# An early token list for the first slot, 16-bit comparisons, and other places for measuring the weights, in an attention and mixture-of-experts kernel

**Profiler page.** One profiled execution on the slowest core, in us unless ns is written; L12 is line 12 of the kernel. 1 busy time (PEld: TensorE's weight loads), 2 busy tenths in 40 slices (PEclk: granted clock), 3 DMA queues, 4 the chain that ended last, 5 costly groups with the idle time before them and its releaser, 6 DMA issues.

```text
span 786.5 us, 21564 instructions
## 1 busy us (share of the span) xinstructions
PE 703.6 (89%) x7926; PEld 514.0 (65%) x7927; DVE 507.6 (65%) x913; ACT 308.0 (39%) x538; POOL 161.4 (21%) x218
## 2 busy tenths in 40 slices
PE   6899997705798989999999998698999999999998
PEld 5666665605556757777777776276777677777775
DVE  7767899994567776758484868565766562333332
ACT  3745678703233333324152435143353442222221
POOL 2556577211011011111011111042212000000000
PEclk9867798957989999999999999789999999999999
DMA  9923101604465574646565556537132210000001
GB/s 213 250 69 94 41 29 31 240 12 164 136 185 176 176 244 114 214 136 189 181 173 187 160 187 173 174 109 179 50 80 66 68 14 2 28 27 17 23 28 41
DMA packets 109279, 92.03 MB, mean 117 GB/s; under 512 B 82800, under 2 KB 82800, under 8 KB 109232
## 3 DMA queue, kind: packets, MB, share of 16 engines
q1 hardware_dynamic: 57776, 59.51, 24.2%
q10 hardware_dynamic: 47056, 17.46, 9.8%
q0 software_dynamic: 4400, 14.42, 6.7%
HBM read 65.95 MB, written 15.47 MB: 104 GB/s over the span
## 4 chain that ended last, share of the span: by engine, by line
PE 46%; DVE 23%; issue 8%; ACT 7%; DVEq 5%; DMA 4%; SPq 3%; POOL 2%; ACTq 1%; POOLq 0%
DVE w_abs L1359 6%; DVE w_ring L1394 4%; PE PT_ps L849 3%; PE PT_ps L851 3%; PE PT_ps L850 3%; PE S_ps L836 3%; PE O_ps L849 3%; PE S_ps L837 3%; PE SO_ps L836 3%; PE O_ps L850 3%; PE S_ps L838 3%; PE SO_ps L837 3%; PE O_ps L851 3%; PE SO_ps L838 3%; ACT w_ring L1011 3%
## 5 line engine op out<-in xcount | busy, mean ns | idle before, releaser
L836 PE MATMUL S_ps<-xT,w_ring 128*128 128x128 f16 x832 | 143.4, 221 | 6.5 <-DMA xT<-x_split 4.3
L837 PE MATMUL S_ps<-xT,w_ring 128*128 128x128 f16 x832 | 143.4, 221 | 0.0
L838 PE MATMUL S_ps<-xT,w_ring 128*128 128x128 f16 x832 | 143.4, 221 | 0.0
L836 PE MATMUL SO_ps<-xT,w_ring 128*128 128x128 f16 x832 | 140.7, 219 | 1.9 <-issue 1.6
L837 PE MATMUL SO_ps<-xT,w_ring 128*128 128x128 f16 x832 | 140.7, 219 | 0.0
L838 PE MATMUL SO_ps<-xT,w_ring 128*128 128x128 f16 x832 | 140.7, 219 | 0.0
L1011 ACT ACTIVATE w_ring<-stages,w_scale 128x1024 f32 (+1 forms) x80 | 85.6, 1137 | 114.4 <-DVE w_scale L1379 70.1
L1394 DVE SCALAR_TENSOR_TENSOR w_ring<-stages,w_scale,w_ring 128x1024 f32 (+1 forms) x80 | 97.7, 1279 | 5.7 <-issue 2.9
L1359 DVE TENSOR_REDUCE w_abs<-stages 128x1 f32<-128x4096 f32 x18 | 79.5, 4419 | 21.1 <-issue 21.1
L849 PE MATMUL PT_ps<-w_ring,h_hi 128*128 128x512 f16 x208 | 79.8, 384 | 10.5 <-DVE h_lo L1582 10.5
L836 PEld LDWEIGHTS S_ps<-xT,w_ring 128*128 128x128 f16 x832 | 82.3, 99 | 10.5 <-issue 6.8
(11 more groups left out here) (304 smaller groups left out, 1233.7 us busy)
## 6 DMA issues: line engine op xcount, KB each, us to landing
stages<-in_moe_w SPq DMA_DIRECT2D x14, 2048.0 KB, 8.8
y_sorted<-y_sb ACTq DMA_DIRECT2D x28, 256.0 KB, 2.3
stages<-in_moe_w SPq DMA_DIRECT2D x8, 512.0 KB, 3.7
stages<-in_moe_w_in SPq DMA_DIRECT2D x2, 2048.0 KB, 9.0
stages<-in_moe_w_out SPq DMA_DIRECT2D x2, 2048.0 KB, 8.9
x2T<-in_q SPq DMA_DIRECT2D x16, 192.0 KB, 3.4
x2T<-in_k SPq DMA_DIRECT2D x16, 192.0 KB, 3.8
stages<-in_v SPq DMA_DIRECT2D x16, 192.0 KB, 3.9
```

Of the source, the lines that this page charges most:

```text
L836: pe.matmul(h, w_hi_c, xT[parity][:, c, :], start=(c == 0), stop=False)
L837: pe.matmul(h, w_hi_c, xT[parity][:, DC + c, :], start=False, stop=False)
L838: last = pe.matmul(h, w1_v2[:, ring, 1, c, f * P:(f + 1) * P], xT[parity][:, c, :], start=False, stop=(c == DC - 1))
```

**Old kernel.**

| what | us |
|---|---|
| median of three runs | 784.94 |
| lowest and highest | 778.15 and 784.94 |
| the profiled execution's own time | 788.22 |
| span of that execution in the trace | 786.5 |
| PE busy | 703.6 (89%) |
| DVE busy | 507.6 (65%) |
| ACT busy | 308.0 (39%) |
| POOL busy | 161.4 (21%) |
| `measure` (L1359), DVE, 18 calls | 79.5, one 4.419 |
| low part of the weights (L1394), DVE, 80 calls | 97.7, one 1.279 |
| high part of the weights (L1011), ACT, 80 calls | 85.6, one 1.137 |

**Computes.**

```python
logits = x @ w_gate
noise_scale = np.log1p(np.exp(x @ w_noise))
noisy_logits = logits + noise_scale * noise
top2 = np.argpartition(-noisy_logits, 2, axis=1)[:, :2]
...                                       # top2_w: softmax over the two
for e in range(E):                        # 8 experts, w1[e] 512 x 1024, w2[e] 1024 x 512
    for k in range(2):
        mask = top2[:, k] == e
        h = np.maximum(x[mask] @ w1[e], 0.0)
        out[mask] += top2_w[mask, k, None] * (h @ w2[e])
...
h = x @ w_in                              # the dense layer, 512 x 2048 and 2048 x 512
g = h * (1.0 / (1.0 + np.exp(-h)))
return (g @ w_out).astype(np.float32)
```

**Modification.** The first slot holds expert 0's first 128 tokens, so its list needs only expert 0's ranks. A one-hot of half the size and 12 matmuls (`FIRST_ps`) give it, and its gather starts before the full list is worked out. The full list is found by TensorE within the first slot's up. The comparisons read 16-bit operands from two tables written earlier (`row_c`, `slot_c`), with the innermost index running over the tokens' tiles. POOL calls one reduction for each kind of weight at the start, and one small indirect DMA ahead of the first gather. The first w2 is measured by ACT with a sum of magnitudes instead of by DVE with a maximum. For the later experts, ACT adds up w2's magnitudes in the expert's second slot, and DVE measures the next w1 in an expert's last slot. TensorE runs 20 and 14 more matmuls on constants (`warm`), whose results nobody reads, around the first slot. Cut to its core:

```diff
 POOL, at the start
-            pool.sem_inc(w_reduced[0], 1)
-            pool.sem_inc(w_reduced[1], 1)
+            pool.wait_ge(zeros_ready, 1)
+            for n in range(2):
+                pool.partition_all_reduce(w_absr[:, n:n + 1], y_pair[0][:, 0, n:n + 1], P, ABSMAX).then_inc(w_reduced[n], 1)
 POOL, routing
+            pool.indirect_dma_start(y_pair[0][:, 1, 0:E], None, noise,
+                                    bass.IndirectOffsetOnAxis(ap=part_i[:, 0:1].bitcast(U32), axis=0)).then_inc(warmed, 16)
+            pool.wait_ge(xs_stored, 16 * NT)
+            pool.wait_ge(warmed, 16)
+            pool.wait_ge(first_ready, 1)
+            pool.indirect_dma_start(rows[0], None, xs, bass.IndirectOffsetOnAxis(ap=first_token[:].bitcast(U32), axis=0))\
+                .then_inc(gathered[0], 16)
             pool.wait_ge(tokens_ready, 1)
-            pool.wait_ge(xs_stored, 16 * NT)
-            for s in range(3):
-                if s:
-                    pool.wait_ge(gathered[s - 1], 16)
+            for s in range(1, 3):
...
 POOL, a slot
-                        pool.wait_ge(gathered[parity], 8 * s + 32 - 8 * parity)
...
-                    with pool.If(first == 1):
-                        reduce_weights(0, e + 1)
+                    with pool.If(second == 1):
+                        reduce_weights(1, e + 1)
                     with pool.If(last == 1):
-                        reduce_weights(1, e + 1)
+                        reduce_weights(0, e + 2)
+            reduce_weights(0, 1)
             slot(0, 0)
 PE
-            pe.wait_ge(onehots_ready, 1)
-            for n in range(2 * NT):
-                last = pe.matmul(TOKEN_ps, to_row[:, n, :], to_slot[:, n, :], start=(n == 0), stop=(n == 2 * NT - 1))
-            last.then_inc(tokens_found, 1)
-            pe.wait_ge(routed, 1)
+            turn_tops(3).then_inc(top_turned, 1)
+            pe.wait_ge(first_rows_ready, 1)
+            for t in range(NT):
+                last = pe.matmul(FIRST_ps, to_first[:, :, t], tok[:, 0, t:t + 1], start=(t == 0), stop=(t == NT - 1))
+            last.then_inc(first_found, 1)
+            spread_powers(3).then_inc(powers_spread, 1)
+            for n in range(WARM_FIRST):
+                pe.matmul(S_ps[0][:, 0, 0:2 * P], warm[:, 0:P], warm, start=True, stop=True)
+            def find_tokens():
+                pe.wait_ge(onehots_ready, 1)
+                for n in range(2 * NT):
+                    last = pe.matmul(TOKEN_ps, to_row[:, :, n], to_slot[:, :, n], start=(n == 0), stop=(n == 2 * NT - 1))
+                last.then_inc(tokens_found, 1)
...
-                    up(0, 0, 0, h_done, h_lo_ready, True, {2: turn_second, 3: turn_w2_tops, 5: spread_w2_powers})
+                    up(0, 0, 0, h_done, h_lo_ready, True, {2: find_tokens})
...
             up_slot(0, 0, 0, True)
+            for n in range(WARM_SECOND):
+                pe.matmul(SO_ps[:, 1, 0:2 * P], warm[:, 0:P], warm, start=True, stop=True)
+            pe.wait_ge(gathered[1], 16)
+            turn_split(XT_ps[1], rows[1]).then_inc(turned, 1)
+            pe.wait_ge(slots_known, 1)
 ACT
+            def sum_first(n):
+                act.wait_ge(first_in[1][n], 16)
+                part = parts(UN)[n]
+                act.activation(w2_first[:, part], stage[1][:, part], ACT.Abs, accum_out=w_part[:, 1, n:n + 1])\
+                    .then_inc(w2_summed, 1)
...
+            def sum_w2(s):
+                second = entry(act, T_SECOND, s)
+                with act.If(second == 1):
+                    e, other = expert_of(act, s), bounded(act, T_OTHER, s, 1)
+                    act.wait_ge(staged[1], 16 * e + 32)
+                    act.sem_inc(act_marks, 1)
+                    act.activation(w2_ring[:, ds(other, 1), 0, :].rearrange("p a n -> p (a n)"), stage[1], ACT.Abs,
+                                   accum_out=w_abs[:, 1:2]).then_inc(w_maxed[1], 1)
             def slot(s, parity):
                 phase = entry(act, T_PHASE, s)
                 with act.If(phase == 2):
                     hidden(s, parity)
                     turn_rows(s + 2, parity)
+                    weights(0, s)
                 with act.If(phase >= 1):
                     take_y(s - 1, 1 - parity)
                 with act.If(phase == 2):
-                    weights(s)
+                    sum_w2(s)
+                    weights(1, s)
 DVE, attention (k counts its 24 steps)
+                if k == 6:
+                    small_steps.add(dve.tensor_single_scalar(row_c[:], iota_c[:].unsqueeze(2).to_broadcast([P, P, 2 * NT]), -1024.0,
+                                                             ALU.add))
 DVE, routing
+            step(dve.scalar_tensor_tensor(first_row[:], member[:, 0, :], -1024.0, rank[:, 0, :], ALU.mult, ALU.add))
+            dve.tensor_tensor(to_first, row_c[:, :, 0:NT], first_row[:].unsqueeze(1).to_broadcast([P, P, NT]), ALU.is_equal).then_inc(first_rows_ready, 1)
+            dve.wait_ge(top_turned, 2)
+            powers_of_row()
+            dve.wait_ge(first_found, 1)
+            dve.tensor_copy(first_token[:], FIRST_ps).then_inc(first_ready, 1)
+            dve.wait_ge(powers_spread, 2)
+            scale_first(1)
...
-            step(dve.tensor_tensor(to_row, iota_c[:].unsqueeze(1).to_broadcast([P, N2, P]),
-                                   row_f[:].unsqueeze(2).to_broadcast([P, N2, P]), ALU.is_equal))
+            dve.tensor_tensor(to_row, row_c[:], row_f[:].unsqueeze(1).to_broadcast([P, P, N2]), ALU.is_equal)
 DVE, a slot
                     hidden(s, parity)
+                    if isinstance(s, int) and s == 0:
+                        measure(0, 1)
...
                     with dve.If(first == 1):
-                        measure_weights(0, e + 1)
-                    with dve.If(last == 1):
-                        measure_weights(1, e + 1)
+                        scale_weights(0, e + 1)
+                        split_lo(0, e + 1, other)
                     if not (isinstance(s, int) and s == 0):
                         measure_y(s - 1)
                     unscale(s, e)
-                    with dve.If(first == 1):
-                        split_lo(0, e + 1, other)
                     with dve.If(last == 1):
+                        scale_weights(1, e + 1)
                         split_lo(1, e + 1, other)
+                        measure(0, e + 2)
                 if not (isinstance(s, int) and s == 0):
                     with dve.If(phase == 1):
-                        measure(1, E)
                         measure_y(s - 1)
```

More of the change, by code:

```diff
@@ L98, in build @@
         iota_c = sb("iota_c", [P, P], F32)
-        tok = sb("tok", [P, NT], F32)
+        row_c = sb("row_c", [P, P, 2 * NT], F16)
+        slot_c = sb("slot_c", [P, P // 4, 2 * NT], F16)
+        tok = sb("tok", [P, 2, NT], F16)
         steps_c = sb("steps_c", [P, NT], F32)
@@ L201, in build @@
         row_i = sb("row_i", [P, 2 * NT], I32)
-        slot_f = sb("slot_f", [P, 2 * NT], F32)
-        row_f = sb("row_f", [P, 2 * NT], F32)
+        slot_f = sb("slot_f", [P, 2 * NT], F16)
+        row_f = sb("row_f", [P, 2 * NT], F16)
         used[0] = 0
         late_x = [carve(DM).bitcast(F16) for _ in range(3)]
-        to_row = carve(NT * P).bitcast(F16).rearrange("p (n r) -> p n r", r=P)
-        to_slot = carve(NT * COLS).bitcast(F16).rearrange("p (n s) -> p n s", s=COLS)
+        to_row = carve(NT * P).bitcast(F16).rearrange("p (r n) -> p r n", n=2 * NT)
+        to_slot = carve(NT * COLS).bitcast(F16).rearrange("p (s n) -> p s n", n=2 * NT)
+        to_first = carve(NT * P // 2).bitcast(F16).rearrange("p (r n) -> p r n", n=NT)
+        first_row = sb("first_row", [P, NT], F16)
+        first_token = sb("first_token", [P, 1], I32)
         slot_token = sb("slot_token", [P, COLS + 3], I32)
@@ L211, in build @@
         s_cmp = carve(COLS * E).rearrange("p (s e) -> p s e", e=E)
-        s_tab = sb("s_tab", [P, 5, COLS], F32)
+        s_tab = sb("s_tab", [P, 6, COLS], F32)
+        e_mid = sb("e_mid", [P, E], F32)
         phase_b = sb("phase_b", [P, COLS], F32)
-        table = sb("table", [P, 7, COLS], I32)
-        T_EXPERT, T_FIRST, T_LAST, T_PHASE, T_USED, T_PARITY, T_OTHER = range(7)
+        table = sb("table", [P, 8, COLS], I32)
+        T_EXPERT, T_FIRST, T_LAST, T_PHASE, T_USED, T_SECOND, T_PARITY, T_OTHER = range(8)
         rows = [xT_g[n][:].rearrange("p c t -> p (c t)") for n in range(2)]
-        row_col = sb("row_col", [P, 1], I32)
+        row_col = [sb(f"row_col{n}", [P, 1], I32) for n in range(2)]
         xT = [sb(f"xT{n}", [P, 2 * DC, P], F16) for n in range(2)]
@@ L254, in build @@
         TOKEN_ps = SO_ps[:, 0, 256:256 + COLS]
+        FIRST_ps = SO_ps[:, 0, 300:301]
         H_ps = [S_ps[0], SO_ps]
@@ L283, in build @@
         member_ready, counted = sem("member_ready"), sem("counted")
+        w2_summed, slots_known, warmed = sem("w2_summed"), sem("slots_known"), sem("warmed")
```

(110 more changed lines are left out.)

8 lines of the change are left out of this document (removed).

**After the run.**

| what | before | changed |
|---|---|---|
| median, us | 784.94 | 795.2 |
| lowest and highest, us | 778.15 and 787.11 | 787.92 and 802.2 |
| span of the traced execution, us | 786.5 | 785.6 |
| DVE busy in it, us | 507.6 | 468.4 |
| ACT busy in it, us | 308.0 | 340.7 |

The account below looks back on a forecast made before the run. TensorE was taken as the limit once the expert stage runs, so gains come only where it waits. 11 - 3 + 12 - 3 + 2 = 19 us off 785 gives 766, called 764 for a few more stalls removed; range 753 to 775 us.

Parts of the forecast that it names:

- The early list: Before the first slot: token list at about 167 us and warmed gather landing at about 171 us, 11 us earlier.
- the second slot's list: At the second slot: its list still needs the full comparison, with 3 us of waiting allowed.
- The warm matmuls: TensorE's clock: warm matmuls give a higher clock, an estimated gain of 2 us.
- the new table in attention: In attention: the table of row numbers, as large as the 3.35 us comparison, costs 3 us.
- The first weights: TensorE's h_lo waits, 10.5 and 5.3 us: 12 of 15.8 us removed, about 5 us from POOL's earlier w1 reduction.
- a reduction called at the start makes the later one cheap: POOL's w1 reduction: one call at the start, and this one put ahead of the next gather, expected about 5 us.
- The step that failed: Later expert stage: w2's measurement goes to ScalarE, w1's to a slot with slack; with TensorE full, brings little.
- The rival that was named: ScalarE, eight experts: w2's 4.42 us sum holds up hidden rows, 35 us against 19, ending at 801 us; slower 0.03.

**Why the prediction was wrong.**

Forecast were 764 us, 753 to 775, faster. Measured were 795.2 us, and a ratio of 1.0125, or 1.0087 when run again.

**The early list: right in size, in part for another reason.** It was priced at 11 us, as a list found earlier and a gather that is faster because a small one has gone ahead of it. From the choice of experts to the first slot's up the changed kernel needs 10.8 us where the kernel before needed 22.7, so 11.9 us came: about 8 from the list (4.7 us to the issue of the gather, in place of 12.8) and about 4 from the gather (3.4 us in place of 7.5). But the slow gather before ran beside the 2 MB load of the next w1, issued 0.1 us ahead of it, and a later one beside such a load took 8.0 us though others had gone ahead of it. So the small gather ahead need not have won anything; no run leaves it out. With this front alone, and the later weights handled as before, the kernel took 770.1 us, 0.983 of the kernel before, which had 782.6 us on that chip.

**The second slot and the clock: small, and near enough.** 3 us were allowed for the second slot's list; from the first slot's up to the second's it took 10.6 us in place of 9.6, so 1 us was lost. The warm matmuls were given 2 us, with no row behind them: the first 24 matmuls of up took 1.50 us in place of 2.71 by PE's timeline, so 1.2 us came, though no run shows the front without them. The 3 us for the new table in attention were not seen: DVE wrote it in 2.33 us, and the front alone gained all that the early list is worth.

**The first weights: 12 us were counted, 1.4 came.** TensorE's waits for h_lo, the low part of the hidden rows, went from 15.8 to 14.4 us. 5 of the 12 us rested on the step that a reduction called at the start makes the later one cheap. It did not: DVE's measurement of w1 ended at 189.1 us and POOL's reduction ran at 195.2, late by 6.1 us where it had been 6.3 (203.1 to 209.5). With one more such call set behind the third gather and y's copy put back, the reduction ran 0.2 us after the measurement, and the extra call bore the 6.25 us instead. The longest wait for h_lo, 7.4 us before and 5.6 in the changed kernel, was still 3.2 us then. The rest of the 12 us was set against waits that came again in like size: 2.0, 3.0 and 3.3 us before, 2.6, 2.4 and 3.8 us after.

**The step that failed**, in its own words: "Later, w2's measurement leaves DVE for ScalarE and w1's moves to a slot with slack; with TensorE full that brings little." It was read off PE's busy share, which says that nothing can be won there. It says nothing of what can be lost. That nothing was to be won held: with y's copy put back these moves won nothing over the front alone, 0.983 both. But the change also moved one call on ScalarE: in an expert's first slot the high part of w1 was put ahead of the copy of y, the result of the slot before. That is the main cause. ScalarE took its calls in the order written, and w1's scale was not there yet: it waited 7.46 us and copied 4.27 us. Behind it stood y, whose down had ended 10 us before, then the hidden rows, and then the transposition of a later slot's rows. This went out 1.6 us behind the 2 MB load of w1, took 8.2 us where others took 3 to 4, and TensorE waited. The time from one expert's load of w1 to the next, with four slots each, went from 42.2 us (371.81 to 414.04), the pace of a full TensorE, to 44.2 us (362.84 to 407.05). The expert stage grew from 321.3 to 339.1 us and took back more than the early start had won. Of these 17.8 us, 11.5 are the six new waits for turned rows and 4.2 are matmuls at a lower clock; the rest is about 2 us net. With y's copy put back ahead of w1's split, and nothing else changed, the stage took 321.0 us and the kernel 769.0 us: 0.983 in place of 1.0125. The one line of order was worth 20 to 23 us, depending on which of the two comparisons of the changed kernel is taken.

**Part of it was clock.** In the changed kernel four waits for h_lo of 2.4 to 5.6 us, in which TensorE stood still, were each followed by a down of 6.9 to 8.3 us in place of 5.35, 9.2 us more in all, and the granted clock of the 20 us stretches that hold them was 0.74 to 0.91, a mean of time at 2.4 GHz and at 1.2 GHz. The kernel before had 5.0 us of it in two downs, so 4.2 us are new.

**The rival that was named, the sum over w2 holding up ScalarE, was half right.** It was put at 4.4 us for each expert; it takes 3.62 us and a read of 0.19 us. With DVE taking the maximum instead, the kernel went to 775.6 us, 0.992. But with y's copy put back and the sum left in, nothing of it was seen, 0.983 with it and 0.983 for the front alone without it. So in these runs the sum hurts only in a queue that is already late. How the loss divides between the two is not settled: each edit alone takes back most of it. The rival's figure of 801 us lies near the measured 795.2 by luck, since it laid the whole loss on the sum.

**Meeting the load of w1 is not enough by itself.** In the kernel before, one transposition per expert met it as well and took 7.3 to 7.9 us, and TensorE never waited for it. With the load held back until w2 was summed, every wait for the turned rows went, and the kernel still took 790.0 us, 1.0125. POOL's gather now met the load, 7.58 us, and TensorE waited 28.6 us for h_lo.

**What to carry to other kernels.**

A full engine says that nothing is to be won there, not that nothing is to be lost. For each call that is moved in the queue of an engine that takes its calls in order, ask what it waits for, and what stands behind it that was ready earlier: here a call that waited 7.46 us went ahead of one whose input was ready, and the cost came out two steps on, on another engine. When a DMA is slow beside a large load, first look for what made it late; here holding the load back only chose another victim.

**What the runs showed of the hardware that was not expected.**

A reduction over the partitions on POOL had about 5 to 6 us ahead of it once, when it was the first one after the first indirect gathers. The two calls at the kernel's start took 0.69 us together, the first 0.13 us after its input. The next, after the gathers, came 6.1 us after its input, 5.3 us of them issue, with two packets on the instruction queue in that time. All later reductions of the changed kernel came 0.2 us after theirs, though gathers stand between them. An extra call behind the third gather bore the time in place of the next one. The Trainium skill, "GPSIMD Engine Reference", section 2.1 Instruction dispatch, says that the first call to freshly loaded code pays a load of approximately 6 µs which no instruction of the profile shows. The size agrees. Why the first calls of the kernel show no such time and a later one does, and whether the gathers have to do with it, no run here shows.

A transposition of 128 rows took 3.1 us alone and 7.3 to 9.7 us right behind a 2 MB load, and an indirect gather 3.4 us alone and 6.8 to 8.0 beside one. In both kernels such a transposition landed 0.7 to 0.9 us after the load had, so it took what was left of the load and a little more. The packets of the one at 408.62 us in the changed kernel (q1 is the load, q10 the transposition), from its issue to 412.5 us and from there to 414.5 us:

```profile
q1 hardware_dynamic: 327, 1.34, 93.5%
...
q1 hardware_dynamic: 129, 0.53, 99.7%
q10 hardware_dynamic: 83, 0.02, 7.6%
```

The columns are packets, MB and share of the 16 DMA engines. For 3.9 us no packet of the transposition moved; then its packets, of about 256 bytes, went out among the load's of about 4 KB. The Trainium skill, "DMA: Bandwidth & Descriptors", section Queues, rings and completion order, says that each DMA engine goes round between the queues packet by packet. The second stretch fits that, since both queues moved packets in it and the smaller ones moved few bytes. The first does not show it, and why it is empty no run here shows.
